# First tile of a fused attention and two-FFN kernel: visits at later places, VectorE's steps in one list, first loads in one queue, two sets of PSUM banks

### What does this kernel compute?

```python
def reference(q, k, v, w_in, w_out1, w_gate, w_val, w_out2):   # q, k, v: (8, 8, 576, 64)
    # attention inside chunks of 64 rows, 9 chunks a head, 8 heads
    s = matmul(q_c, k_c.T) / sqrt(64); s -= max(s); p = exp(s); p /= sum(p) + 1e-9
    x = matmul(p, v_c)                      # heads side by side: (4608, 512)
    h = maximum(x @ w_in, 0)                # w_in (512, 2048)
    y = (h * h) @ w_out1                    # (2048, 512)
    g = y @ w_gate                          # (512, 1536)
    return (g * sigmoid(g)) * (y @ w_val) @ w_out2
```

### What was edited?

Only the work ahead of the tiles and the first tile differ in their order, with a small part of the second tile.

1. The visits of the first tile stand at places 5, 15, 21, 27 in place of 3, 11, 17, 23. All other tiles keep theirs.
2. VectorE's cuts of weights and of the hidden blocks in the first tile are entries of the list of steps. The first shift, normalize and turn of unit 5 go with those of unit 1 to the second tile (`STEPS_SECOND`).
3. SyncE loads v of units 0 and 1, weight part 0, v of units 2 and 3, weight parts 2 and 1, one behind the other. GpSimd loaded the weight parts before, each behind waits for loads of q, k and v, and rounded parts 2 and 1 itself. It now rounds part 2 alone and then starts the fourth load; ScalarE rounds part 1.
4. Ahead of the tiles, the turned q and k and the banks that they pass through have two sets, and so have the maxima and the banks of weighed values. The x of units 2 and 3 is rounded and cut straight from its banks, without a copy.

```diff
-    VISIT_FIRST, VISIT_A, VISIT_B, VISIT_C = 3, 11, 17, 23
-    STEPS_FIRST = {0: [(TURN_QK, 1)], VISIT_FIRST: [(SHIFT, 0), (NORMALIZE, 0), (TURN_PROBS, 0)], 5: [(SHIFT, 1), (NORMALIZE, 1)],
-                   6: [(TURN_PROBS, 1)], 7: [(TURN_QK, 2)], 8: [(TURN_QK, 3)], **STEPS_LATE}
+    VISITS = {11: VISIT_A, 17: VISIT_B, 23: VISIT_C}
+    VISITS_FIRST = {5: VISIT_FIRST, 15: VISIT_A, 21: VISIT_B, 27: VISIT_C}
+    STEPS_SECOND = {0: [(SHIFT, 1), (NORMALIZE, 1)], 2: [(TURN_PROBS, 1)], 5: [(TURN_QK, 2)], 7: [(TURN_QK, 3)], **STEPS_LATE,
+                    26: [(SHIFT, 5), (NORMALIZE, 5)], 28: [(TURN_PROBS, 5)]}
+    STEPS_FIRST = {0: [(CUT_W1, 3), (CUT_HIDDEN, 2)], 2: [(CUT_W1, 4), (CUT_HIDDEN, 3), (TURN_QK, 1)],
+                   4: [(CUT_HIDDEN, 4), (CUT_W1, 5)], 5: [(SHIFT, 0), (NORMALIZE, 0)], 6: [(CUT_W1, 6), (CUT_HIDDEN, 5), (TURN_PROBS, 0)],
+                   7: [(SHIFT, 1), (NORMALIZE, 1)], 8: [(CUT_W1, 7), (CUT_HIDDEN, 6)], 9: [(CUT_W1, 8), (TURN_PROBS, 1)],
+                   10: [(CUT_HIDDEN, 7), (TURN_QK, 2)], 12: [(CUT_W1, 9), (CUT_HIDDEN, 8)], 13: [(TURN_QK, 3)],
+                   14: [(CUT_W1, 10), (CUT_HIDDEN, 9)], 15: [(CUT_X, 0), (CUT_X, 1), (SHIFT, 2), (NORMALIZE, 2)],
...
+                   26: [(CUT_HIDDEN, 15)], 27: [(CUT_X, 3), (SHIFT, 4), (NORMALIZE, 4)],
+                   28: [(CUT_HIDDEN, 16), (TURN_PROBS, 4)], 30: [(CUT_HIDDEN, 17)]}
...
-        flipped = [acc[3], hb[1]]
+        flipped = ((acc[3], hb[1]), (acc[0], hb[0]))
+        scored_first = lambda n: acc_all[:, 1:3, 0:HALF] if n == 1 else scored
+        weighed_first = lambda n: scored if n % 2 else acc_all[:, 1:3, 0:HALF]
...
             for n in range(UNITS):
                 load_first(sp, n, False)
-            for n in range(UNITS):
-                load_v_first(n)
+            load_v_first(0)
+            load_v_first(1)
+            load_w1(sp, W1_LOADS[0])
+            load_v_first(2)
+            load_v_first(3)
+            load_w1(sp, W1_LOADS[1])
+            load_w1(sp, W1_LOADS[2])
...
-            pool.wait_ge(q_loaded_first[2], QK_FIRST)
-            pool.wait_ge(k_loaded_first[2], QK_FIRST)
-            load_w1(W1_LOADS[0])
-            scale_ahead(0)
-            scale_ahead(1)
-            pool.wait_ge(v_loaded_first[2], V_UNIT)
-            load_w1(W1_LOADS[1])
-            scale_ahead(2)
-            pool.wait_ge(v_loaded_first[3], V_UNIT)
-            load_w1(W1_LOADS[2])
+            for n in range(UNITS - 1):
+                scale_ahead(n)
             round_w1(W1_LOADS[1])
-            round_w1(W1_LOADS[2])
-            load_w1(W1_LOADS[3])
+            load_w1(pool, W1_LOADS[3])
...
             def weigh_ahead(n):
                 pe.wait_ge(pt_ready, n + 1)
                 pe.wait_ge(v_loaded_first[n], V_UNIT)
-                if n > 0:
-                    pe.wait_ge(x_copied, n)
+                if n == 1:
+                    pe.wait_ge(sm_shift, UNITS)
+                if n >= 2:
+                    pe.wait_ge(x_copied, n - 1)
...
-            for n in range(UNITS - 1):
-                flip_q(n)
-                flip_k(n)
-                score_ahead(n)
+            flip_q(0)
+            flip_k(0)
+            score_ahead(0)
+            flip_q(1)
+            flip_k(1)
+            flip_q(2)
+            score_ahead(1)
+            flip_k(2)
             flip_q(3)
+            score_ahead(2)
             flip_k(3)
             turn_probs_ahead(0)
             score_ahead(3)
             weigh_ahead(0)
+            turn_probs_ahead(1)
             first_hidden(0, 0, True)
-            turn_probs_ahead(1)
             first_hidden(1, 0, True)
...
             def round_x(n):
-                act.wait_ge(x_copied, n + 1)
-                nc.scalar.activation(x[:, 0, 0, n, :], x_raw[:, n, :], ACT.Copy).then_inc(x_hi, 1)
+                if n < 2:
+                    act.wait_ge(x_copied, n + 1)
+                    nc.scalar.activation(x[:, 0, 0, n, :], x_raw[:, n, :], ACT.Copy).then_inc(x_hi, 1)
+                else:
+                    act.wait_ge(attn, n + 1)
+                    nc.scalar.activation(tokens(x[:, 0, 0, n, :]), two_banks(weighed_first(n)), ACT.Copy).then_inc(x_hi, 1)
...
             round_x(1)
-            copy_x(2)
             round_x(2)
-            copy_x(3)
             round_x(3)
+            round_w1(W1_CUTS[2])
...
-            cut_hidden(0, 0)
+            for f in range(LAG):
+                cut_hidden(0, f)
             turn_qk(UNITS, 1, 0)
-            cut_hidden(0, 1)
             tile1(0, 0, True, True)
```

More of the change, by code:

```diff
@@ L93, in chunk_attention_two_ffn @@
-    STEPS = {3: [(TURN_QK, 2)], 5: [(TURN_QK, 3)], **STEPS_LATE}
-    STEPS_FIRST = {0: [(TURN_QK, 1)], VISIT_FIRST: [(SHIFT, 0), (NORMALIZE, 0), (TURN_PROBS, 0)], 5: [(SHIFT, 1), (NORMALIZE, 1)],
-                   6: [(TURN_PROBS, 1)], 7: [(TURN_QK, 2)], 8: [(TURN_QK, 3)], **STEPS_LATE}
-    def steps(place, first, last):
-        table = STEPS_FIRST if first else STEPS
-        return [(part, c) for part, c in table.get(place, []) if c < UNITS or not last]
+    VISIT_FIRST, VISIT_A, VISIT_B, VISIT_C = range(4)
@@ new lines, in chunk_attention_two_ffn @@
+    VISITS = {11: VISIT_A, 17: VISIT_B, 23: VISIT_C}
+    VISITS_FIRST = {5: VISIT_FIRST, 15: VISIT_A, 21: VISIT_B, 27: VISIT_C}
+    visits_of = lambda first: VISITS_FIRST if first else VISITS
+    TURN_QK, SHIFT, CUT_X, NORMALIZE, TURN_PROBS, CUT_HIDDEN, CUT_W1 = range(7)
+    STEPS_LATE = {11: [(CUT_X, 0), (CUT_X, 1), (SHIFT, 2), (NORMALIZE, 2)], 12: [(TURN_PROBS, 2)],
+                  17: [(CUT_X, 2), (SHIFT, 3), (NORMALIZE, 3)], 18: [(TURN_PROBS, 3), (TURN_QK, 4)], 20: [(TURN_QK, 5)],
+                  23: [(CUT_X, 3), (SHIFT, 4), (NORMALIZE, 4)], 24: [(TURN_PROBS, 4)]}
@@ L101, in chunk_attention_two_ffn, with steps @@
+    def steps(place, first, second, last):
+        table = STEPS_FIRST if first else STEPS_SECOND if second else STEPS
+        return [(part, c) for part, c in table.get(place, []) if part >= CUT_HIDDEN or c < UNITS or not last]
     assert B == GROUPS and 2 * D == P and 2 * CHUNK == P and S == COLS + CHUNK
@@ L156, in chunk_attention_two_ffn @@
         at += 4 * P
-        top = place("top", [P, GROUPS], F32, at)
+        top = [place(f"top{i}", [P, GROUPS], F32, at + 192 * i) for i in range(2)]
         total = [place(f"total{i}", [P, GROUPS], F32, at + 64 + 64 * i) for i in range(2)]
@@ L181, in chunk_attention_two_ffn @@
         q_first, k_first, v_first = (place(f"{n}_first", [P, 2, COLS], F32, at_x1 + 2 * KB * i) for i, n in enumerate("qkv"))
+        qt_odd, kt_odd = (place(f"{n}_odd", [P, COLS], F32, at_x1 + (6 + i) * KB) for i, n in enumerate(("qt", "kt")))
         qt = place("qt", [P, COLS], F32, at + 4 * KB)
@@ L204, in chunk_attention_two_ffn @@
         halves = hb_ab[:, :, :].rearrange("p b (h n) -> p (b h) n", h=2)
-        assert VISIT_A // 2 % 2 == VISIT_C // 2 % 2 == 1
+        assert all(place // 2 % 2 == 1 for a in (VISITS, VISITS_FIRST) for place, kind in a.items() if kind in (VISIT_A, VISIT_C))
         UPPER, LOWER, LEFT, RIGHT = halves[:, 2:5:2, :], halves[:, 3:7:3, :], halves[:, 4:7:2, :], halves[:, 5:8:2, :]
@@ L282, in pt_of, with qk_turned_of @@
             return (pt, pt_odd)[n % 2]
+        def qk_turned_of(n):
+            return ((qt, kt), (qt_odd, kt_odd))[n % 2]
         q_buffers, k_buffers = (qn[:, 0, :], qn[:, 1, :], qt[:, :]), (kn[:, 0, :], kn[:, 1, :], kt[:, :])
@@ L301, in load_first, with load_w1 @@
                                  ).then_inc((k_loaded_first if keys else q_loaded_first)[n], 16)
+        def load_w1(engine, i):
+            g = i // 2
+            if i % 2 == 0:
+                engine.dma_start(w1_from(i).rearrange("p (c n) -> p c n", c=DC), w_in_v[g]).then_inc(w1_loaded[i], 16)
+            else:
+                engine.dma_start(w1_from(i).rearrange("p (f n) -> p f n", f=2), w_out1_v[g]).then_inc(w1_loaded[i], 16)
         def steps_under(end):
@@ L617, in weigh, with before_visit @@
                 mm.then_inc(attn, 1)
-            def before_visit(t, place, last):
+            def before_visit(t, place, kind, last):
                 n = UNITS * (t + 1)
-                if place == VISIT_FIRST:
+                if kind == VISIT_FIRST:
                     pe.wait_ge(qk_turned, 2 * (n + 2))
                     pe.wait_ge(x_lo, n)
-                elif place == VISIT_A:
+                elif kind == VISIT_A:
                     pe.wait_ge(h_relu, F1 * t + place // 2 + 5)
@@ L642, in before_visit, with visit @@
                         pe.wait_ge(qk_turned, 2 * (n + 6))
-            def visit(t, tile, place, first, last):
+            def visit(t, tile, kind, last):
                 n = UNITS * (t + 1)
-                if place == VISIT_FIRST and first:
+                if kind == VISIT_FIRST:
                     score(n, tile, 0, True)
                     score(n + 1, tile, 1)
-                elif place == VISIT_A:
+                elif kind == VISIT_A:
```

(90 more changed lines are left out.)

49 lines of the change are left out of this document (22 added, 27 removed).

### Where does the old version spend its time?

The page is one execution under the profiler, slowest core; times in us unless marked ns, Lnnn a source line. Parts: engine busy times, 40 slices in busy tenths (PEclk is TensorE's granted clock), DMA queues, the critical chain, the costliest instruction groups (busy, mean ns, idle before and its releaser), DMA issues.

```text
span 1668.6 us, 25674 instructions
## 1 busy us (share of the span) xinstructions
PE 1657.8 (99%) x9421; PEld 1367.1 (82%) x9421; DVE 865.8 (52%) x1376; ACT 541.6 (32%) x866; POOL 414.9 (25%) x687
## 2 busy tenths in 40 slices
PE   8999999999999999999999999999999999999999
PEld 6788888888888888888888888888888888888887
DVE  5873636455463636341234355565556555565552
ACT  5543334333333333333332121142213222232112
POOL 3126677666666620000500010011001010000000
PEclk9999999999999999999999999999999999999999
DMA  7734435434444432004134655536552565426521
GB/s 187 188 63 120 109 102 123 119 102 117 108 121 102 101 82 45 31 14 178 49 101 132 192 170 156 147 96 187 154 151 83 173 181 152 126 77 179 156 70 51
DMA packets 257372, 199.98 MB, mean 120 GB/s; under 512 B 192096, under 2 KB 192096, under 8 KB 255200
## 3 DMA queue, kind: packets, MB, share of 16 engines
q1 hardware_dynamic: 236576, 132.17, 31.4%
q0 software_dynamic: 17408, 57.17, 10.5%
q10 hardware_dynamic: 3264, 8.91, 1.4%
HBM read 155.19 MB, written 42.99 MB: 119 GB/s over the span
## 4 chain that ended last, share of the span: by engine, by line
PE 97%; DMA 1%; DVE 1%; SPq 1%; issue 0%; POOL 0%; ACT 0%; DVEq 0%; ACTq 0%; POOLq 0%
PE hb_ab L586 54%; PE acc L586 41%; PE hb_ab L615 1%; PE hb_ab L599 1%; SPq L394 0%; DMA w_raw<-in_moe_w_in 0%; DMA w_raw<-in_moe_w_out 0%; SPq L299 0%; DVE pt L1173 0%; DMA v_first<-in_v 0%; POOL w L468 0%; DVE tmp L1144 0%; DVE total L1153 0%; DVE tmp L1162 0%; DVE top L1138 0%
## 5 line engine op out<-in xcount | busy, mean ns | idle before, releaser
L586 PE MATMUL hb_ab<-xc,w_slot 128*128 128x512 f32 x2016 | 465.6, 389 | 0.0
L586 PEld LDWEIGHTS hb_ab<-xc,w_slot 128*128 128x128 f32 x2016 | 378.3, 188 | 79.1 <-issue 0.7
L586 PE MATMUL acc<-hid,w 128*128 128x512 f32 x1728 | 415.1, 389 | 2.1 <-DVE kn L1124 1.1
L586 PE MATMUL hb_ab<-x,w 128*128 128x512 f32 x1719 | 417.0, 391 | 0.1
L586 PEld LDWEIGHTS acc<-hid,w 128*128 128x128 f32 x1728 | 324.2, 188 | 70.1 <-DVE kn L1124 1.5
L586 PEld LDWEIGHTS hb_ab<-x,w 128*128 128x128 f32 x1719 | 320.3, 188 | 68.9 <-issue 1.3
L586 PE MATMUL acc<-w,hid 128*128 128x512 f32 x1296 | 303.7, 389 | 0.0
L586 PEld LDWEIGHTS acc<-w,hid 128*128 128x128 f32 x1296 | 243.3, 188 | 50.5
L1183 DVE TENSOR_TENSOR hid<-tmp,hid 128x512 fp32r<-128x512 f32 x144 | 110.1, 765 | 322.0 <-ACT hid L923 321.8
L918 ACT ACTIVATE hid_raw<-hb_ab 128x512 f32<-128x512 f32 x144 | 85.6, 595 | 347.2 <-PE hb_ab L586 347.2
L554 POOL DMA_DIRECT2D out<-y_out x56 | 29.4, 528 | 581.7 <-ACT y_out L1035 579.7
(11 more groups left out here) (121 smaller groups left out, 1243.5 us busy)
## 6 DMA issues: line engine op xcount, KB each, us to landing
w_slot<-sums SPq DMA_DIRECT2D x384, 256.0 KB, 2.8
sums<-cut_out POOLq DMA_DIRECT2D x96, 256.0 KB, 3.1
vn<-in_v SPq DMA_DIRECT2D x136, 64.0 KB, 2.7
mid<-y_raw ACTq DMA_DIRECT2D x8, 1024.0 KB, 4.9
b_raw<-mid POOLq DMA_DIRECT2D x4, 2048.0 KB, 8.6
out<-y_out POOLq DMA_DIRECT2D x64, 128.0 KB, 2.9
qn<-in_q SPq DMA_DIRECT2D x88, 64.0 KB
kn<-in_k SPq DMA_DIRECT2D x88, 64.0 KB
```

The lines of the kernel that those rows point to most:

```text
L586: mm = nc.tensor.matmul(dst, stat[a], mov[b], start=first and i == 0, stop=last and i == 2, skip_group_check=more)
```

### How long did it take before?

| | |
|---|---|
| median of 3 runs | 1669.2 us (1669.03 to 1669.39) |
| profiled execution's own time | 1670.13 us |
| its span | 1668.6 us |
| TensorE busy | 1657.8 us (99%) |
| VectorE busy | 865.8 us (52%) |
| ScalarE busy | 541.6 us (32%) |
| GpSimd busy | 414.9 us (25%) |
| chain that ended last | TensorE 97%, DMA 1%, VectorE 1%, SyncE's queue 1% |

### Did it help?

About level: a run takes 0.14% less time than it did.

| | before | after |
|---|---|---|
| median, first comparison (17 runs each) | 1668.99 us | 1666.67 us |
| median, second comparison (21 and 11 runs) | 1669.22 us | 1666.80 us |
| ratio, with its 95% interval | | 0.9986 (0.9979 to 0.9992); again 0.9984 (0.9975 to 0.9993) |
| span of the two traces of each | 1668.6, 1668.0 us | 1665.0, 1664.3 us |

The kernel is 2.3 to 2.4 us faster, 0.14% to 0.16%. 1665.4 us had been forecast, and of the three outcomes the one given the greater chance (faster by over 0.2%, 0.58) did not come; the second (within 0.2%, 0.36) did.

What follows compares the result with a forecast made beforehand. TensorE, 99% busy and without idle time from 60 us, was taken as the bound, so only earlier losses could return: 2.1 + 2.0 = 4.1 us, less about 0.3, giving 1669.2 - 3.8 = 1665.4 us, range 1663.4 to 1667.8.

Steps and rivals of the forecast that it cites:

- two waits in the first tile: First tile: TensorE's 1.1 us wait for the second unit's turned k and 1.0 us for a weight part go, 2.1 us.
- earlier start of full-rate work: Ahead of the tile: second banks bring scores 1 to 1.5 us sooner, no copy waits; start 2 us before 24.15 us.
- 0.3 us for new waits: First tile's last visit: x cut just ahead of the next tile's first hidden block adds small waits, about 0.3 us lost.
- a threat that ends: Weight loads ahead of the tiles: the new order starts the last about 4 us sooner, covering the earlier start; no gain counted.
- The 6.5 us that the prediction set against 6.98 for the first 27 matmuls: Start of full-rate work: 27 matmuls took 6.98 us against 6.5 at the next block's pace; nothing counted.
- The start of the last of three chained loads 4 us earlier: Weight loads: 5.46 us load, GpSimd's 1.97 us round and 6.54 us load stood chained; the last starts about 4 us sooner.
- The way to the slower side: VectorE, 40 to 80 us: fixed-order steps queue behind a late result, TensorE held 1 to 2 us at several places; about 1672 us.

### Why the prediction's way was right, and its size too large

The prediction said 1665.4 us: 2.1 us from two waits in the first tile that later visits and a list by deadline would remove, plus 2.0 us from an earlier start of full-rate work, less 0.3 us for new waits. The kernel took 1666.67 us, 2.3 us under before instead of 3.8 (2.4 in a second comparison). Both kernels were traced twice, and "pairs" below are a trace of each. The range of 1663.4 to 1667.8 us held it; the likeliest outcome that was named, faster by over 0.2%, did not come.

**The main cause of the gain is the pair of an earlier start and later visits; neither half gives it alone.** With the list of steps and the places alone the kernel gained 0.6 us by the medians, within its uncertainty (ratio 0.9998, 0.9989 to 1.0007). With the new loads and banks alone it lost 1.8 us (1.0012, 1.0003 to 1.0021). Together they gain 2.3 to 2.4 us, where the two alone add up to a loss of 1.2. The reason is the k of tile 1's second unit. With the new loads and banks at the old places, TensorE stands at the first visit from 37.7 us, 0.9 us sooner than before, and VectorE has turned this k at 40.6 us, 1.0 us later than before, since SyncE, which now starts weight parts too, started its load 5.6 us later. TensorE waits 3.0 us there in place of 1.1; behind the wait its granted clock is 0.50 for some 3.3 us, which costs about 1.6 us more. At the new place 5 the visit comes at 43.1 to 43.9 us, 3 us and more behind the turn, and waits for nothing. Of the half with loads and banks it is the second sets of banks that carry the gain once the places are later: with them undone alone the kernel was 0.9 us under before, with the old loads put back alone 2.1.

**The step that failed: that two terms, 2.1 and 2.0 us, could be added.** Alone, the first gave 0.6 us and the second, with the loads that came with it, a loss of 1.8. That the range held the time owes something to luck: the prediction did not see that the new order starts the load of k later, which cost nothing only because the visit was moved in the same change.

**The 2.1 us for the two waits in the first tile** were read as fixed from one trace. The wait for the cut of a weight part is steady: 1.0 and 0.9 us in two traces of the kernel before, and gone in all seven traces with the new lists. The one of 1.1 us ahead of the first visit isn't: in a second trace of the same kernel it was 0. There TensorE reached the first output block 0.8 us later, and VectorE had turned the k 2.7 us sooner, at 36.9 in place of 39.6 us, because the weight part that it cuts ahead of this turn had started to load at 26.50 and not at 28.26 us. So this wait hung on the weights, which the prediction set apart as a threat that ends and counted at nothing. From the first output block to the first weighing visit of the second tile the two traces of before took 125.91 and 124.48 us, and every kernel with the new lists 123.26 to 123.34 us: in these traces the removal is worth 2.7 and 1.2 us.

**The 2.0 us for the earlier start** were nearly right at the mark that the prediction used, and less so where it counts. Full-rate work starts at 22.39 and 22.53 us in place of 24.15 and 24.28, 1.8 us sooner. Waits for a copy of x (two of 0.8 us) are gone and those for the turned k are down from 2.3 to 1.3 us, while the wait for GpSimd's scaled probabilities grew from 0.2 to 1.4. With the banks undone alone full-rate work started at 24.21 us and the kernel took 1.4 to 1.5 us more. At the first output block the lead over before was 0.8 us in the first pair of traces (30.18 against 30.97) and 2.4 in the second (29.42 against 31.78), 1.6 on the average. In the first pair 1.0 us went to a wait that the prediction didn't see: ScalarE's round of a weight part that landed at 25.65 us stood ahead of the first relu. With the relu moved ahead of that round the median was 2.9 us under before in place of 2.3 to 2.4; the intervals overlap, so that this order is better is likely and not shown. (The 6.5 us that the prediction set against 6.98 for the first 27 matmuls is nearer 6.3, since blocks of 12 start 2.72 us apart; it counted nothing for it.)

**Why the traces show more than the medians.** In the two pairs of traces these two terms come to 3.4 and 3.6 us, close to the forecast 3.8. But the traced executions of before took 1670.13 and 1669.56 us, over their medians of 1668.99 and 1669.22, and those of the changed kernel 1666.53 and 1665.86, under 1666.67 and 1666.80. A usual execution of before therefore loses less than either of its traces shows, and the prediction, made from the slower of them, counted a loss that is not always there. Which of the waits is smaller in a usual execution no trace shows.

**The start of the last of three chained loads 4 us earlier** came true in the first pair of traces (24.07 against 28.26 us; 23.91 against 26.50 in the second), and no weight part was waited for in the first tile. With the later visits in place little of the gain comes from it: with the loads and rounds of before put back alone the changed kernel was still 2.1 us under before, and the 0.2 to 0.3 us between them can't be told from nothing. The page "DMA: Bandwidth & Descriptors" of the Trainium skill, section "Issuing engines are not separate DMA queues", says that transfers started by different engines run on the same 16 DMA engines and interleave. That the first parts cost the kernel the same within 0.3 us from GpSimd's queue or SyncE's is in keeping with it and doesn't prove it.

**The 0.3 us for new waits in the last visit** did not come: the profile of the changed kernel lists no wait of TensorE behind the first relu.

**The way to the slower side** that was named (VectorE's list queueing behind one late result, 1672 us) did not happen with the new list. It is close to what the old list does with the new loads and banks: 1670.98 us, behind one late load of k.

What stays open: what the new loads and the new banks each do alone with the old places, where the loads make k later and the banks bring TensorE there sooner; what makes GpSimd start the same load of the old order, behind v, up to 4 us apart from execution to execution (19.47, 19.61, 20.76 and 23.81 us in four traces); and whether the round ahead of the relu costs 0.5 us in the median.

### What carries over to other kernels?

A wait that stands ahead of a fixed-order consumer is slack for everything ahead of it: before a sum adds "start earlier" to "wait less", ask what the wait hangs on. If it hangs on a load and not on the start, an earlier start only lengthens it, and the two changes have to be made together. A load that is moved into another engine's queue also delays what stands behind it there; look at who waits for those loads. One trace shows one execution; where its time lies off the median by as much as the terms of the sum, the waits of a second trace should be read before they are counted. When a chore such as a round moves to another engine, look at what stands behind it in that engine's order.

### What did the runs show of the hardware?

After a stop of 3.0 us TensorE's granted clock fell to 0.50 (42.0 to past 45.0 us in the trace of the kernel with the new loads and banks alone), though TensorE had been at work again for 1.3 us when it fell: with about 1.6 us on top, the cost of that one wait was half as large again. After the waits of 1.0 to 1.1 us in the first trace of the kernel before it stayed at 1.00.

VectorE's cut of x (two operands in SBUF, 0.69 us) took 2.07, 1.38 and 1.18 us in traces where GpSimd's round of a weight part ran near it, and GpSimd's round took 2.02 us beside a cut of VectorE and 1.05 alone. The cleanest pair is in the first trace of the kernel before:

```profile
26.18 1.22 DVE L1128 TENSOR_TENSOR w<-w_raw,w 128x1024 fp32r<-128x1024 f32 x1
26.29 2.02 POOL L468 TENSOR_SCALAR w<-w_raw 128x1024 fp32r<-128x1024 f32 x1 [2.26 <-DMA w_raw<-in_moe_w_out]
```

The round starts 0.11 us behind the cut and ends 0.91 us behind the cut's end at 27.40 us, nearly as if it had run only then. In the trace of the kernel with the new lists and places alone, beside the cut of 2.07 us, it was the other way round: the cut's record starts 0.46 us ahead of GpSimd's, the cut grew, and GpSimd's round took 1.06 us. What decides which of the two grows these runs don't show. The page "SBUF — State Buffer" of the Trainium skill, section "Who interferes with whom", says that a VectorE instruction with two SBUF inputs contends with a GpSimd instruction that reads SBUF; the two rows agree. The cuts of x that read one operand from PSUM took 0.68 to 0.69 us in every trace of a kernel with two sets of banks, also where one ran beside GpSimd's round (23.15 us beside a round of 1.05 us from 23.07 us, in the first trace of the changed kernel).
